# An attention and two feed-forward blocks on one core: other queues for the first loads, other places for the zeroing, and multiplications of zeroes before the first scores

## The edit

The r loads of both first batches are issued by ScalarE at the start, without a wait, and SyncE issues k and w of both, then waits for all six before it issues u and the tokens. VectorE zeroes the first half of A, then only the halves of rB that are not loaded (four instructions), then the second half of A; the mask copy moves behind level 0. GpSimd zeroes k_prev and v_prev after level 0, and the state (before on VectorE) after level 1. TensorE multiplies zeroes three times (512 columns each) once half of A is zero, and three times three 128x128 blocks of the identity in slots 2, 3 and 4. ScalarE's third weight load no longer waits for the masks.

```diff
@@ -148,6 +148,7 @@
         zeroed = sem("zeroed")
         rb_zeroed = sem("rb_zeroed")
         a_zeroed = sem("a_zeroed")
+        state_zeroed = sem("state_zeroed")
         minus_ident_done = sem("minus_ident_done")
         lo_full = sem("lo_full")
         mask_step = sem("mask_step")
@@ -442,9 +443,9 @@
 
             for b in range(2):
                 load_kw(b, 0)
-                if b == 0:
-                    sp.wait_ge(rb_zeroed, 2)
-                load_r(b, 0)
+            for b in range(2):
+                sp.wait_ge(kw_in[b], 32)
+                sp.wait_ge(r_in[b], 32)
             sp.dma_start(ub[:, :, :].rearrange("p h d -> p (h d)"),
                          u.rearrange("(o h) d -> o (h d)", o=1).partition_broadcast(P)).then_inc(const_in, 16)
             for b in range(2):
@@ -558,6 +559,7 @@
                 if isinstance(a, int) and a == duo == j == 0:
                     pe.wait_ge(mask_step, 2 * MASKED + 2)
                     pe.wait_ge(a_zeroed, 2)
+                    pe.wait_ge(state_zeroed, 1)
                 after(pe, k_scaled, a, STEPS, k_nth(a, duo, LEVELS - 1, j))
                 for q in range(PAIRS):
                     last = nc.tensor.transpose(ps_sc[:, j, q * P:(q + 1) * P], kT[2 * duo + j][:, q, :], ident[:, :])
@@ -676,9 +678,27 @@
                               stop=(cols.stop % TOK == 0 or cols.stop == PIECE))
                 last.then_inc(lo_full, 1)
 
+            idle_bank = ps_acc[:, 2, :]
+
+            def spin_up():
+                pe.wait_ge(a_zeroed, 1)
+                zeros = A[:, 0, :, :, :].rearrange("p q o t -> p (q o t)")
+                for _ in range(3):
+                    mm(idle_bank, zeros[:, 0:P], zeros[:, 0:TOK], start=True, stop=True)
+
+            def keep_up(i):
+                if i == 0:
+                    pe.wait_ge(mask_step, 2 * MASKED + 2)
+                for c in range(3):
+                    mm(idle_bank[:, c * P:(c + 1) * P], ident[:, :], ident[:, :], start=True, stop=True)
+
             def weights_early(i):
                 if i in LO_SLOTS:
                     weight_rest(LO_SLOTS.index(i))
+                elif 2 <= i < LO_SLOTS[0]:
+                    keep_up(i - 2)
+
+            spin_up()
 
             run_tile_0(duo_steps, weights_early, begin, late, part, end)
             run_tile(1, duo_steps, part, end)
@@ -888,12 +908,13 @@
                     if n == max(later - 3, loads_before(later)[1]):
                         load_piece2(later)
 
+            for b in range(2):
+                for o, rows in enumerate(HEAD_ROWS):
+                    act.dma_start(rB[b][rows, o, :, :], rc[b, 0, o]).then_inc(r_in[b], 16)
             with nc.allow_non_contiguous_dma(reason="384 numbers, once"):
                 act.dma_start(gcol[:, :], rms_g.rearrange("(c p) -> p c", p=P)).then_inc(const_in, 16)
             act.wait_ge(kw_in[1], 32)
             for n in range(len(stage)):
-                if stage1_of[n] == 2:
-                    act.wait_ge(mask_ready, 1)
                 load_piece(n)
             act.wait_ge(const_in, 32)
             nc.scalar.activation(warm[:, :], gcol[:, 0:1], ACT.Silu)
@@ -1169,16 +1190,24 @@
                 dve.wait_ge(wt2_hi, n + 1)
                 tt(lo, stages2[stage_of[n]], hi.bitcast(F32), ALU.subtract).then_inc(wt2_lo, 1)
 
+            def zero_attention(j):
+                nc.vector.memset(A[:, j, :, :, :].rearrange("p q o t -> p (q o t)"), 0.0).then_inc(a_zeroed, 1)
+
+            zero_attention(0)
             for j in range(2):
-                nc.vector.memset(rB[j][:, :, :, :], 0.0).then_inc(rb_zeroed, 1)
-
-            nc.vector.memset(A[:, :, :, :, :].rearrange("p j q o t -> p (j q o t)"), 0.0).then_inc(a_zeroed, 1)
-            nc.vector.memset(state[:, :, :], 0.0).then_inc(a_zeroed, 1)
+                for o, rows in enumerate(HEAD_ROWS):
+                    nc.vector.memset(rB[j][rows, 1 - o, :, :], 0.0).then_inc(rb_zeroed, 1)
+            zero_attention(1)
+            dve.wait_ge(rb_zeroed, 4)
             dve.wait_ge(a_zeroed, 2)
-            dve.wait_ge(mask_step, 2 * MASKED)
-            nc.vector.tensor_copy(mask[:, 1:1 + MASKED, :].rearrange("p l m -> p (l m)"),
-                                  masks_f[:, T // 2:(1 + MASKED) * T // 2]).then_inc(mask_ready, 1)
-            dve.wait_ge(mask_ready, 1)
+
+            def first_duo_slot(i):
+                if i == 1:
+                    dve.wait_ge(mask_step, 2 * MASKED)
+                    nc.vector.tensor_copy(mask[:, 1:1 + MASKED, :].rearrange("p l m -> p (l m)"),
+                                          masks_f[:, T // 2:(1 + MASKED) * T // 2]).then_inc(mask_ready, 1)
+                    dve.wait_ge(mask_ready, 1)
+
             def part_and_weights(n, p):
                 part(n, p)
                 if p % 2 and p // 2 < len(pieces) - EARLY:
@@ -1191,7 +1220,7 @@
             def late(n):
                 add_to_state(0, 0, 1)
 
-            run_tile_0(duo_steps, nothing, begin, late, part_and_weights, end)
+            run_tile_0(duo_steps, first_duo_slot, begin, late, part_and_weights, end)
             run_tile(1, duo_steps, part, end)
             with dve.Fori(2, TILES - 1) as a:
                 run_tile(a, duo_steps, part, end)
@@ -1318,11 +1347,16 @@
                                         ).then_inc(mask_step, 1)
             nc.gpsimd.affine_select(out=ident[:, :], in_=ident[:, :], compare_op=ALU.not_equal, fill=1.0,
                                     base=0, pattern=[[-1, P]], channel_multiplier=1).then_inc(mask_step, 2)
-            nc.gpsimd.memset(minus_half[:, :], -0.5).then_inc(zeroed, 1)
-            for buf in (k_prev, v_prev[0], v_prev[1]):
-                nc.gpsimd.memset(buf[:, :, :], 0.0).then_inc(zeroed, 1)
-            pool.wait_ge(zeroed, 6)
-            run_tile_0(duo_steps, nothing, nothing, nothing, part, nothing)
+            def first_duo_slot(i):
+                if i == 1:
+                    nc.gpsimd.memset(minus_half[:, :], -0.5).then_inc(zeroed, 1)
+                    for buf in (k_prev, v_prev[0], v_prev[1]):
+                        nc.gpsimd.memset(buf[:, :, :], 0.0).then_inc(zeroed, 1)
+                    pool.wait_ge(zeroed, 6)
+                if i == 3:
+                    nc.gpsimd.memset(state[:, :, :], 0.0).then_inc(state_zeroed, 1)
+
+            run_tile_0(duo_steps, first_duo_slot, nothing, nothing, part, nothing)
             run_tile(1, duo_steps, part, nothing)
             with pool.Fori(2, TILES - 1) as a:
                 run_tile(a, duo_steps, part, nothing)
```

## What the kernel has to compute

```python
for t in range(S):                      # attention, per batch and head
    cur = np.einsum('bhd,bhe->bhde', u[None] * kt, vt)
    y[:, :, t] = np.einsum('bhd,bhde->bhe', rt, state + cur)
    state = wt[:, :, :, None] * state + np.einsum('bhd,bhe->bhde', kt, vt)
...
xn = x / rms * rms_g                    # first block: 384 -> 1536 -> 384
g = xn @ w_gate
x = (g * (1.0 / (1.0 + np.exp(-g))) * (xn @ w_val)) @ w_out
...
h = np.maximum(np.maximum(x @ w1, x @ w2), x @ w3)   # second block: 384 -> 768 -> 384
return h @ w_out2
```

## Where the time went without the edit

| | before |
|---|---|
| median of three runs | 1016.76 us |
| profiled execution, its own time | 1015.82 us |
| profiled execution, span | 1014.1 us |
| PE busy | 986.0 us (97%) |
| DVE busy | 552.7 us (54%) |
| POOL busy | 407.4 us (40%) |
| ACT busy | 276.8 us (27%) |
| first scores on PE start at | 8.10 us |

### Its profile

The page is one execution under the profiler, slowest core; times in us unless marked ns, Lnnn a source line. Parts: engine busy times, 40 slices in busy tenths (PEclk is TensorE's granted clock), DMA queues, the critical chain, the costliest instruction groups (busy, mean ns, idle before and its releaser), DMA issues.

```text
span 1014.1 us, 16375 instructions
## 1 busy us (share of the span) xinstructions
PE 986.0 (97%) x5752; PEld 871.1 (86%) x5752; DVE 552.7 (54%) x911; ACT 276.8 (27%) x541; POOL 407.4 (40%) x396
## 2 busy tenths in 40 slices
PE   6798999999999999999999999999999999999998
PEld 5798999888888888888888888888888889898988
DVE  8897789776766767676767666233331212122221
ACT  2433232313132322323142312433321212121211
POOL 6445556455555556365555455222121211111111
PEclk9899999999999999999999999999999999999999
DMA  5643041222030402122120500222201010101000
GB/s 193 205 121 116 27 123 52 77 78 80 18 99 10 133 22 82 42 83 72 41 83 1 156 1 5 94 63 64 93 14 50 16 47 16 47 23 39 23 8 31
DMA packets 36208, 64.54 MB, mean 64 GB/s; under 512 B 4928, under 2 KB 22720, under 8 KB 36160
## 3 DMA queue, kind: packets, MB, share of 16 engines
q1 hardware_dynamic: 30288, 52.12, 16.0%
q10 hardware_dynamic: 5872, 11.80, 3.8%
HBM read 54.46 MB, written 9.44 MB: 63 GB/s over the span
## 4 chain that ended last, share of the span: by engine, by line
PE 90%; DVE 5%; issue 2%; POOL 1%; ACT 1%; DMA 0%; SPq 0%; DVEq 0%; POOLq 0%; ACTq 0%
PE ps_gv L505 12%; PE ps_gv L507 12%; PE ps_gv L506 12%; PE ps_sc L524 11%; PE ps_acc L505 8%; PE ps_acc L507 8%; PE ps_acc L506 8%; PE ps_desk L550 4%; PE ps_sc L505 2%; PE ps_sc L507 2%; PE ps_sc L506 2%; PE ps_desk L545 2%; PE ps_sc L572 1%; PE ps_desk L505 1%; PE ps_desk L507 1%
## 5 line engine op out<-in xcount | busy, mean ns | idle before, releaser
L1263 POOL TENSOR_TENSOR kT<-kT,wT 128x256 f32<-128x256 f32 x164 | 173.7, 1059 | 152.8 <-PE ps_sc L524 108.6
L524 PE MATMUL ps_sc<-rB,kT 128*96 128x128 f32 (+4 forms) x1152 | 153.0, 278 | 15.0 <-DVE rB L1011 8.7
L524 PEld LDWEIGHTS ps_sc<-rB,kT 128*96 128x96 f32 (+4 forms) x1152 | 144.2, 180 | 26.1 <-DVE rB L1011 12.4
L1236 POOL TENSOR_TENSOR h_lo<-act_h,h_hi 128x512 fp32r<-128x512 f32 (+1 forms) x83 | 105.1, 1266 | 105.2 <-ACT h_hi L771 100.1
L1337 POOL TENSOR_TENSOR h_lo<-h2f,h_hi 128x512 fp32r<-128x512 f32 x36 | 46.3, 1285 | 247.5 <-ACT h_hi L959 247.5
L1011 DVE TENSOR_TENSOR rB<-rB,wT 128x512 f32<-128x512 f32 x144 | 116.0, 811 | 45.1 <-PE ps_sc L524 41.0
L983 DVE TENSOR_TENSOR act_h<-act_h,ps_gv 128x512 f32<-128x512 f32 (+1 forms) x84 | 51.2, 609 | 114.7 <-PE ps_gv L507 114.2
L1035 DVE COPY_PREDICATED A<-mask,ps_sc 126x512 f32<-126x512 uint8 (+4 forms) x120 | 100.0, 834 | 0.0
L505 PE MATMUL ps_gv<-x_hi,wg_hi 128*128 128x512 f32 (+1 forms) x252 | 96.8, 384 | 1.8 <-DVE x_lo L1127 1.2
L767 ACT ACTIVATE act_h<-ps_gv 128x512 f32<-128x512 f32 (+1 forms) x84 | 44.9, 535 | 195.5 <-PE ps_gv L507 195.4
L771 ACT ACTIVATE h_hi<-act_h 128x512 fp32r<-128x512 f32 (+1 forms) x84 | 47.9, 571 | 183.5 <-DVE act_h L983 183.3
(11 more groups left out here) (143 smaller groups left out, 1909.5 us busy)
## 6 DMA issues: line engine op xcount, KB each, us to landing
kT<-in_k_channels SPq DMA_DIRECT2D x24, 256.0 KB, 3.6
wT<-in_w_channels SPq DMA_DIRECT2D x24, 256.0 KB, 4.2
rB<-in_r_channels SPq DMA_DIRECT2D x48, 128.0 KB, 2.7
kL<-in_k_tokens SPq DMA_DIRECT2D x24, 192.0 KB, 2.4
rL<-in_r_tokens SPq DMA_DIRECT2D x24, 192.0 KB, 2.5
vL<-in_v_tokens SPq DMA_DIRECT2D x24, 192.0 KB, 2.4
x_scratch<-x1s SPq DMA_DIRECT2D x6, 768.0 KB, 4.3
xn<-x_scratch SPq DMA_DIRECT2D x6, 768.0 KB, 4.4
```

What stands on the lines that cost most here:

```text
L524: last = mm(ps_sc[lefts, j, q * T:(q + 1) * T], kT[2 * duo + j][:, q, lefts], rights, start=True, stop=True)
L1236: tt(h_lo[:, f % 2, toks], act_h[:, f % 2, toks], h_hi[:, f % 2, toks].bitcast(F32), ALU.subtract).then_inc(h_lo_done, 1)
L1263: tt(half(kT[b][:, :, :], h, 0), half(kT[b][:, :, :], h, 0), block_decay(b, h, 1), ALU.mult).then_inc(k_scaled, 1)
```

## Forecast, written ahead of the run

The prediction took the first duo's late r load, then a nearly full VectorE, as the bound. 2.9 (loads) - 0.4 (mask copy) + 0.4 (TensorE) = 2.9 us, perhaps 0.2 lost later: 1014.1 us, 8 in 10 between 1012.2 and 1016.2.

## On the chip

New time over old: 0.9977, so close to no change.

The changed kernel took 1014.88 us (median of 10 runs, 1013.91 to 1017.64), beside 1017.15 us for the kernel before in 10 runs on the same chip (1015.90 to 1019.06): ratio 0.9977, with a 95% interval of 0.9968 to 0.9985. That is 2.3 us less, by the ratio 1.5 to 3.3. One run of the kernel before, beside the last experiment, took 1235.32 us in a slow state of the chip (mean clock 0.754) and is left out of every comparison.

A forecast was written before the change was run, and what follows sets the result against it.

The forecast's parts named there:

- TensorE's pace: First levels of attention: multiplying zeroes from 2 us brings faster scores; 0.4 us gained, as VectorE is nearly full beside it.
- The loads: First duo: six loads issued early, last in at about 7.1 us; VectorE's second scaling moves from 9.98, 2.9 us gained.
- VectorE's 0.4 us for the mask copy: First duo: the mask copy, 0.44 us, formerly done in a gap, now lies between levels; 0.4 us lost.
- the rival's mechanism: Start: GpSimd's zeroing stretches VectorE's instructions, zero products delay scores, first weight split comes late; 1018.3 us, no separate chance given.
- The state's zeroing: First duo: this zeroing, 1.34 us, leaves VectorE for a GpSimd gap; no term in the sum.
- Its two amounts for TensorE itself: First levels: TensorE gains some 2.5 us by the faster pace and spends about 2 on the extra blocks.
- The rest is shifted by it: Rest of the program: shifted by the 2.9 us sum, weights also loading earlier; perhaps 0.2 us lost where shifted stages meet.

The follow-up runs named there:

- the last experiment: The changed kernel with 16 more multiplications of the identity ahead of the first transposes of x: 1015.02 us, ratio 0.9987 to the changed kernel.

## Looking back

### Why the prediction came out right, and where its steps were wrong

The forecast was 1014.1 us (1012.2 to 1016.2) and faster; measured were 1014.88, and 2.3 us gained instead of 2.7. The total held; the sum behind it did not, and that the two agree is in part luck: 0.8 of the 2.3 us come from something that no step of the forecast named.

**The main cause** is TensorE's pace in the first levels of attention, which the prediction had as its smallest term of gain (0.4 us). Without the multiplications, loads and zeroing as changed, the kernel took 1016.34 us beside 1017.64 before: 0.9 us by the ratio, so about 1.4 of the 2.3 us hang on the multiplications (0.2 to 2.7 by the two intervals together, an estimate). On the kernel before, without the earlier loads, the same multiplications gave 0.5 us (ratio 0.9995, not told from nothing): TensorE then idled 2.5 us before the first scores, its clock stood at 0.51 of full speed, close to 1.2 of 2.4 GHz, and 8 records of scores took 2.08 us. Prolonged until the scores came, they gave 1.0 us (0.1 to 1.9), and the records took 1.17. In the changed kernel the earlier loads shorten that idle time, so that the scores follow the zeroes at once. That the multiplications gain more in this company is argued from the clock: the gains of 0.5, 1.0 and 1.4 us are not told apart by their intervals. Nor do the runs separate the zeroes ahead of the scores from the identities behind them. The Trainium skill, in "TensorE: Matmul & The Clock Gate", Part 1, says that this clock is halved when the engine has been idle and full when it has been busy; the traces agree, with 2.08 us after 2.5 us of idleness and 1.10 right behind the zeroes.

**The loads: 2.9 us promised, 1.2 delivered, none left by itself.** The prediction had the last of the six loads (k, w and r of both batches) in at 7.1 us, by the 3.90 us that one r took, as it said, alone; in fact w of its batch was still under way beside it. Six at once took longer: the last w landed at 8.6 us, 6.41 after its issue, the last r took 6.0 us for the same 128 KB, and VectorE scaled r of batch 1 at 8.76 us instead of 9.98. The step that failed was to carry over a transfer's time from less busy DMA engines (share 0.72 from 3 to 6 us before, 1.00 after). Without the multiplications nothing of the 1.2 us was left where VectorE began level 4, the fifth of the seven levels: 21.58 us.

**VectorE's 0.4 us for the mask copy was more.** In its new place beside GpSimd it took 0.84 us, not 0.44, in the first trace (0.49 and 0.59 in the two others), and VectorE's product of w ahead of it 1.06. VectorE began level 1 at 11.58, 11.12 and 11.75 us in the changed kernel's three traces, and at 11.26, 11.56 and 12.04 in those of before: of the earlier loads' lead 0.1 us is left there on average. Half of the rival's mechanism (GpSimd's moved work stretches VectorE's) did happen. The state's zeroing did fit in GpSimd's gap, 1.38 us at 13.93, as forecast.

**TensorE's pace: 0.4 us forecast, about 1.4 measured.** Its two amounts for TensorE itself (2.5 us gained on the scores, 2 spent on the extra blocks) were near: the first 32 records of scores took 4.5 us instead of 7.7, so 3.2 less, and the extra identities took 2.5. The argument for so small a term was that VectorE is nearly full beside it. But VectorE waited in turn for the slow scores: TensorE was busy without a gap from 14 us, and the two instructions of level 4 followed it. In the changed kernel's two traces in which the clock stayed up, VectorE began level 4 at 19.9 and 19.5 us, and on the kernel before with the multiplications alone at 20.6, prolonged at 20.8; in the third trace, in which it fell, at 21.1; in the four traces with the kernel before's loads and pace at 20.5 to 21.7; with the changed loads alone at 21.6.

**"The rest is shifted by it": no.** Two things happened behind. Near 140 us, at the end of level 6 of tile 1's first duo, the changed kernel gained 0.8 us on the kernel before, because a sum of VectorE started 0.11 us behind the GpSimd instruction that it waits for instead of 0.46, so that the product behind it came ahead of GpSimd's next and took 0.61 us instead of 1.34. The kernel before with nothing changed but three more instructions in those two engines' zeroing showed the same 0.8 us in its one trace, the kernel before with the multiplications alone didn't, so this part is an accident of where the instructions lie and no merit of the loads or of the multiplications. Against it, time outside the span grew from 1.7 to 2.0 us. Of the 0.9 us that the changed loads and zeroing gave without the multiplications, that leaves about 0.3 (0.9 less 0.8, plus 0.2 for that kernel's time outside the span), which the interval doesn't tell from nothing. So the 2.3 us add up as an estimate to 1.4 for the multiplications, 0.8 for the accident and 0.1 for all the rest, the longer time outside the span included.

And between 30 and 50 us what is left of the lead depends on TensorE's clock and on when a piece of w_out lands (37.8 to 40.6 us in the three traces of the changed kernel). **This stays open:** its three traces (1015.38, 1016.53 and 1017.10 us) are all slower than its median, and two of before (1015.82 and 1016.02) over a microsecond faster than theirs; only the third of before (1017.11) is a usual one, so no trace shows a usual pair. Counted from the first trace of before, the changed kernel's three stood at -0.6, -0.8 and +0.6 us at 37 us (minus is ahead) and at +0.1, +1.9 and +1.2 at 60; the two other traces of before at +1.2 and +1.1, then +0.2 and +1.2. In none of the three is an early lead on that trace still there at 60 us, so the way by which the timed 1.4 us reach the end is not seen in a trace. With the idle time at 38 to 43 us filled by multiplications, the clock didn't fall there and the median was 1015.02 us, no better; so filling it brought nothing that can be measured.

### What to carry to other kernels

Before a multiplication is judged by its neighbours' load, compare its time with that of the same shape later in the trace: 2.07 us for 8 records against 1.79 for 16 was worth about 1.4 us of the kernel. Multiplications of zeroes bring the first scores to the fast pace only if these follow without a long gap (2.08 us for 8 records after 2.5 us idle, 1.10 to 1.17 without), so when the loads land and how long the zeroes last have to be planned together. Where a change adds or drops a few instructions, look for steps in the lead over the old trace far behind it (here 0.8 us at 140 us) before the gain is credited to the idea, and don't size a gain of 0.2% by one pair of traces.

### What the runs showed of the hardware

- The column of the granted clock reads 1.00 for the first 17 us before the change although the scores run at half speed there (2.07 us for 8 records, 1.1 with TensorE busy beforehand): ahead of the clock's first recorded change the durations are what counts.
- With the multiplications the clock can fall between the early levels too: in the third trace of the changed kernel, after 1.96 us of idleness, the next 8 records took 1.94 us at a granted clock of 0.5, although in the first trace the same kernel kept full speed through a gap of 1.5 us there. The executions' mean clock goes with their time: at 0.998 the changed kernel took 1013.9 to 1014.6 us, at 0.997 1014.9 to 1015.4, at 0.995 1016.5, at 0.992 1017.1 and 1017.6.
- Where GpSimd began first, VectorE's two-input instruction did not end before GpSimd's: the 128x4 product of w took 1.01 us when GpSimd's began 0.01 us before it, and 0.65 us when it began 0.37 us before, and ended 0.02 to 0.03 us behind GpSimd's in both. A 128x384 product took 1.34 us when GpSimd's product began 0.09 us ahead of it, ending 0.42 us behind it, and 0.61 us when it came 0.27 us ahead of GpSimd's. The Trainium skill, "GPSIMD Engine Reference", section 1, says that GpSimd's way to SBUF is shared with VectorE, with contention where VectorE's instruction has two inputs in SBUF; these have, and the trace agrees.
- Three more small instructions at the start moved VectorE's start behind its releaser near 138 us from 0.09 to 0.45 us, and that of the next instruction from 0.46 to 0.11, in all six traces that had them and in none of the five without. The 0.36 us are not added; they lie one instruction earlier. What does it isn't shown.
